# Transposes of the rows two slots ahead, moved behind the transposes of the relu outputs

### What is the reference?

```python
def _moe2_ref(x, w_gate, w_output_gate, w1, w2):     # 1536 tokens, D = 512, E = 8, F = 1024
    e_idx = np.argmax(x @ w_gate, axis=1)
    ...
    for e in range(E):
        mask = e_idx == e
        if not mask.any():
            continue
        h = np.maximum(x[mask] @ w1[e], 0.0)
        ye = h @ w2[e]
        out[mask] = gate_w[mask, None] * eom[mask, e, None] * ye
```

### Which lines change?

In the loop's turn the block with `turn_x`, its wait for the gathered rows, and the wait that stands behind it, move from behind layer 1 to behind `turn_h`. The four transposes of rows now follow the eight of relu outputs directly, and the low pass of layer 2 comes after both. The programs of the other engines stay as they were.

```diff
                             pe.wait_ge(xs_ready, s + 2)
                             pe.wait_ge(wsplit_lo, w1_split)
                             layer1(u + 1, half1)
-                            with pe.If(s + 2 < n):
-                                pe.wait_ge(x_in[(u + 2) % RING], s0 * (16 // RING) + ((u + 2) // RING * 16 + 16))
-                                turn_x((u + 2) % RING)
-                            pe.wait_ge(table_ready, 1)
                         pe.wait_ge(wsplit_lo, w2_split)
                         pe.wait_ge(y_sb, s + 1)
                         for f in range(FEC):
...
                             pe.wait_ge(relu_dve, s + 2)
                             pe.wait_ge(hs_ready, 2 * s + 2)
                             turn_h()
+                            with pe.If(s + 2 < n):
+                                pe.wait_ge(x_in[(u + 2) % RING], s0 * (16 // RING) + ((u + 2) // RING * 16 + 16))
+                                turn_x((u + 2) % RING)
+                            pe.wait_ge(table_ready, 1)
                         pe.wait_ge(hs_ready, 2 * s + 2)
                         for f in range(FEC):
                             ins = layer2(u, half2, hs_lo, f)
```

### Where does the old version spend its time?

One profiled execution on the slowest core, in us unless ns is written; L12 is line 12 of the kernel. 1 busy time (PEld: TensorE's weight loads), 2 busy tenths in 40 slices (PEclk: granted clock), 3 DMA queues, 4 the chain that ended last, 5 costly groups with the idle time before them and its releaser, 6 DMA issues.

```text
span 606.9 us, 9789 instructions
## 1 busy us (share of the span) xinstructions
PE 546.1 (90%) x2965; PEld 453.0 (75%) x2966; DVE 255.0 (42%) x535; ACT 263.0 (43%) x559; POOL 98.0 (16%) x193
## 2 busy tenths in 40 slices
PE   2799987999999999999999997068999999999993
PEld 2687875888888888888888886046888887888872
DVE  4556673445533224423223325639122238852110
ACT  3678874555644324434423326037132247742121
POOL 2444990000000000200000200220112111221001
PEclk9899998999999999999999999558999999999998
DMA  9999412233200000400000330379311119711000
GB/s 273 245 261 251 120 33 71 73 105 97 77 0 1 0 1 2 70 1 0 1 0 1 73 136 1 73 265 398 136 36 53 52 37 309 300 35 40 17 17 23
DMA packets 29532, 55.87 MB, mean 92 GB/s; under 512 B 3999, under 2 KB 11807, under 8 KB 29496
## 3 DMA queue, kind: packets, MB, share of 16 engines
q1 hardware_dynamic: 26136, 47.82, 26.9%
q0 software_dynamic: 3072, 7.15, 3.9%
q10 hardware_dynamic: 288, 0.44, 0.2%
HBM read 48.11 MB, written 7.14 MB: 91 GB/s over the span
## 4 chain that ended last, share of the span: by engine, by line
PE 82%; DVE 4%; DMA 3%; ACT 3%; issue 3%; SPq 2%; POOL 1%; DVEq 0%; ACTq 0%; POOLq 0%
PE bank L591 77%; PE bank L780 2%; DMA qd<-in_q 2%; DMA estage<-in_w 1%; SPq L327 1%; ACT bank L861 1%; PE bank L761 1%; ACT wexp L854 1%; PE bank L704 1%; PE bank L622 1%; DMA xg<-x_rows,gidx 1%; DVE wexp L1043 1%; DVE nmax L1056 0%; SPq L315 0%; ACT probT L881 0%
## 5 line engine op out<-in xcount | busy, mean ns | idle before, releaser
L591 PE MATMUL bank<-x_hl,win_hi 128*128 128x512 f32 x384 | 118.5, 390 | 0.0
L1222 DVE SCALAR_TENSOR_TENSOR hexp<-hexp,bank 128x512 f32<-128x512 f32 x48 | 33.0, 687 | 145.2 <-ACT hexp L955 145.2
L953 ACT ACTIVATE hexp<-bank 128x512 f32<-128x512 f32 x48 | 28.7, 597 | 129.0 <-PE bank L591 124.9
L591 PEld LDWEIGHTS bank<-x_hl,win_hi 128*128 128x128 f32 x384 | 71.9, 188 | 14.9
L591 PE MATMUL bank<-wexp,xs_hi 128*128 (+1 forms) x240 | 78.9, 411 | 3.4 <-DVE xs_lo L1043 1.4
L591 PE MATMUL bank<-wout_hi,g_hi 128*128 128x512 f32 x192 | 76.7, 399 | 4.8 <-DVE g_lo L1043 4.8
L591 PE MATMUL bank<-wout_lo,g_hi 128*128 128x512 f32 x192 | 75.3, 392 | 0.0
L591 PE MATMUL bank<-wout_hi,g_lo 128*128 128x512 f32 x192 | 75.3, 392 | 0.0
L591 PE MATMUL bank<-x_hl,win_lo 128*128 128x512 f32 x192 | 74.8, 389 | 0.0
L591 PE MATMUL bank<-wexp,hs_hi 128*128 x240 | 58.6, 396 | 1.7 <-ACT hs_hi L854 1.7
L591 PEld LDWEIGHTS bank<-wexp,xs_hi 128*128 128x128 f32 x240 | 47.0, 197 | 15.9 <-issue 3.0
(11 more groups left out here) (154 smaller groups left out, 793.5 us busy)
## 6 DMA issues: line engine op xcount, KB each, us to landing
estage<-in_w SPq DMA_DIRECT2D x40, 512.0 KB, 6.5
vW<-in_v SPq DMA_DIRECT2D x48, 96.0 KB, 6.6
stage<-in_w_in SPq DMA_DIRECT2D x16, 256.0 KB, 2.8
stage<-in_w_out SPq DMA_DIRECT2D x16, 256.0 KB, 2.6
kT<-in_k SPq DMA_DIRECT2D x8, 400.0 KB, 6.6
x_rows<-xrow SPq DMA_DIRECT2D x3, 1026.0 KB
qd<-in_q SPq DMA_DIRECT2D x8, 384.0 KB, 10.6
natv<-in_v SPq DMA_DIRECT2D x4, 768.0 KB, 11.0
```

Of the source, the lines that this page charges most:

```text
L591: return pe.matmul(o, l, r, start=start, stop=stop, skip_group_check=True)
L953: act.activation(hexp[:, F % 2, :], HB[F % 2][:, :], ACT.Relu, scale=-1.0).then_inc(h_neg, 1)
L1222: dve.scalar_tensor_tensor(out=hexp[:, F % 2, :], in0=hexp[:, F % 2, :], scalar=-1.0, in1=HB[F % 2][:, :], op0=ALU.add, op1=ALU.max).then_ ...
```

### How long did it take before?

| | us |
|---|---|
| median of 3 runs | 607.73 (607.11 to 609.5) |
| the profiled execution, its own time | 608.65 |
| its span in the trace | 606.9 |
| TensorE matmul busy in the span (PE) | 546.1 (90%) |
| VectorE busy (DVE) | 255.0 (42%) |
| ScalarE busy (ACT) | 263.0 (43%) |

### Did it help?

New time over old: 1.0278, so slower.

| | before | after |
|---|---|---|
| median of 6 runs, us | 609.51 (607.11 to 616.02) | 629.37 (622.93 to 630.3) |
| ratio to before, 95% interval | | 1.0278 (1.0241 to 1.0316) |
| span of the profiled execution, us | 606.9 | 627.3 |
| TensorE matmul busy in it, us | 546.1 | 554.7 |

The kernel became 2.8% slower; the interval is worth 14.7 to 19.3 us of 609.5. Every ratio here is taken from fast runs alone and is not the quotient of the two medians, which lie 19.9 us (3.3%) apart. TensorE has as many instructions as before (2,965 matmuls in both traces) and yet 8.6 us more busy time, 4.8 of them in the expert slots (windows 399:607 before and 403.7:627.3 after).

What follows compares the result with a forecast made beforehand. The prediction took TensorE as the limit in the expert slots. It summed 3.8 + 4.3 + 2 = 10.1 us, plus 0.7 for a lowered clock, to 618.5 us, between 613 and 623; chance of slower 0.91.

Steps and rivals of the forecast that it cites:

- nothing to gain on TensorE: Expert slots: the change takes no work away, and joining the transpose blocks saves no pause at the seam.
- The prediction's other side: Transpose/matmul seams cost 0.3 us more in each of 13 turns, splits have more slack: 605 us; chance of faster 0.04.
- the pauses: Layer 1 in two turns waits for later-split layer-1 weights: 3.8 us more in one, about 4.3 in the turn before.
- the relu two turns later: VectorE still lags by 3.9 us, its relu ending near 541.3 where TensorE wants it about 538.35; taken as 2 us.
- the clock: A lowered clock after two pauses of over 4 us could add a little: 0.7 us.
- the turns without weights to split: These stay even: the rows' parts need about 1.4 us and the low pass of layer 2 covers 2.09.

### Why was the prediction wrong?

**Main cause.** The kernel became 2.8% slower (1.0278, interval 1.0241 to 1.0316) because ScalarE and VectorE split the next expert's layer-1 weights behind the rows of slot s+2, and these rows now come out of TensorE 4.5 us later (their transposes start 4.51 us behind the end of layer 1, where they followed it directly). With the weights split ahead of the rows, and TensorE's new order kept, the loss was gone (ratio 0.9994, interval 0.9957 to 1.0031); with TensorE's old order, and the weights held until the transposes of the relu outputs were done, most of it was there (1.0289, interval 1.0213 to 1.0365; 13.2 of the 15.7 us that the expert slots lost). In the changed kernel's trace layer 1 waits 4.94 and 4.92 us for these weights, where it waited 0.40 and 0.71.
The Trainium skill says on its page "TensorE: Matmul & The Clock Gate" (section "Architectural detail: the array is 16× 32×32, not 1× 128×128") that ScalarE and VectorE work off their queues strictly in order. The trace agrees: ScalarE stood idle for 7.14 us in front of the rows' part while the weights came next in its program; with the weights put first, it split them right behind the relu, with no such wait.

**Right: nothing to gain on TensorE.** The prediction saw no pause at the seams that one block of 12 transposes would save. With the weights' split put first and TensorE's new order kept, the expert slots took 198.8 us against 197.4 before: no gain showed, and no loss beyond 1.4 us. The prediction's other side, 605 us because the seams would be saved, did not come.

**Right: the pauses.** The prediction held that the weights' split, standing behind the late rows, makes layer 1 start 3.8 us later in one turn and 4.3 us (given without a sum) in the turn before it, 8.1 us; the trace shows 4.21 (4.92 less 0.71) and 4.54 (4.94 less 0.40), 8.75 us. Most of the 0.4 us that 3.8 lacks is VectorE's lag: its first chunk of weights started 1.36 us behind ScalarE's (526.83 less 525.47), where the prediction took 0.98.

**Right: the relu two turns later, the size in part by luck.** The prediction let VectorE's late relu stall TensorE there. Its times gave 2.95 us (541.3 less 538.35); it took 2 of them because idle time on VectorE would absorb some, without a sum for it. TensorE waited 1.99 us.

**Wrong: the clock.** The prediction put 0.7 us on "a lowered clock after two pauses". This is the term that was mis-sized; it measured 4.5 us. In both layers 1 behind a pause the granted clock began at 0.50, 1.2 GHz, and the layers took 7.75 and 8.15 us instead of 5.68 and 5.70: 4.5 us. With 20 matmuls without use put into the two pauses, which stayed as long, the same layers took 5.69 and 5.70 us at a granted clock of 1.00, while the transfers ran on at 347 and 339 GB/s; so it is the idle time that lowers the clock. The Trainium skill describes this on the same page (section "HAM oscillation — how this bites in real kernels"): in its example a tile that has waited some microseconds for data starts at the lower clock, and each such wait pays anew. The trace agrees, with 2.07 us for one pause and 2.45 us for the other.
The kernel before had shown the price already, in its first two layers 1 (timeline of TensorE, then the granted clock, third number from the end, in two windows):

```profile
401.38 1.22 PE L591 MATMUL bank<-wexp,xs_hi 128*128 128x512 f32 x2 [1.41 <-DVE xs_lo L1043]
...
409.78 0.60 PE L761 MATMUL bank<-ident,xg 128*128 128x128 f32 x4
411.83 1.07 PE L780 MATMUL bank<-ident,hs 128*128 128x128 f32 x8 [1.45 <-DVE hs L1328]
413.72 0.85 PE L591 MATMUL bank<-wexp,xs_hi 128*128 x2 [0.83 <-issue]
...
420.97 0.60 PE L761 MATMUL bank<-ident,xg 128*128 128x128 f32 x4
...
414.00:416.00 2.00, 2.00 (x6) 1.57 (x6) 2.00 (x2) 2.00 (x4) 0.00 (x0) 0.55 1.06 389
416.00:418.00 2.00, 2.00 (x7) 1.55 (x6) 2.00 (x4) 2.00 (x3) 0.00 (x0) 0.60 1.06 397
```

The first came behind 18.32 us of idle time, four transposes and another 1.41 us; it began at a granted clock of 0.50 and took 8.40 us up to the next transposes (401.38 to 409.78), where others take 5.7 us. Ahead of the second, TensorE had been idle twice, 1.45 and 0.83 us, with eight transposes between, and the granted clock was 0.55 and 0.60; it took 7.25 us (413.72 to 420.97). So a slow start cost 2.7 and 1.55 us there; two like these come to far more than 0.7.

**Nearly right: the turns without weights to split.** The prediction had them stay even, because the rows' parts would be done under the low pass. In them the rows' parts end at 444.05 us in one turn and layer 1's first weight load follows at 444.39, 0.27 us after the load before it had ended, where in the kernel before the loads went on without a gap. Such a turn became 0.1 us longer (12.51 instead of 12.42 us from output to output); over some nine turns that is somewhat under 1 us.

**The sum.** 8.75 + 4.5 + 2.0 us are 15.3 of the 15.7 us that the expert slots lost (197.4 to 213.1); the longer quiet turns, and a first turn that was 0.7 us shorter for a reason that no run shows, leave the rest. With 4.5 us for the clock in place of 0.7 the prediction's own sum would have been 14.6 us and its time 622.3 us. 15.7 us on 607.73 are 623.4 us, just outside the range that ended at 623. The measured median of 629.37 us lies another 6 us above that: 1.8 us because the kernel before came to 609.51 in six runs instead of 607.73 in three, and 4.2 us that no run traces to the change, so their cause stays open. They are close to the 4.7 us by which the changed kernel's trace reached the slots late: the part ahead of the expert slots, with the same program, took 399.65 to 401.08 us in the traces of four kernels and 405.36 us in that of the changed one, and the runs of the kernel before spread from 607.11 to 616.02 us.

### What carries over to other kernels?

When a producer's step is moved back, look at what stands behind its consumer in the consumer's own program: work that needs nothing of the moved step waits with it, and here that work, not the rows, held up the next layer. Before moving such a step, put the consumers' independent work ahead of the wait. And price a pause of TensorE of several microseconds at its length plus the slow start behind it: here 4.9 us idle cost another 2.07 and 2.45 us.

### What did the runs show of the hardware?

The price of the slow start is not fixed. In the kernel with TensorE's old order and the weights held, pauses of 4.63 and 4.61 us were followed by layers of 8.39 and 7.08 us, so almost equal pauses cost 2.7 and 1.4 us. In the changed kernel a single idle stretch of 1.99 us, behind layers that had run without a gap, left the granted clock at 1.00; in the kernel before, idle stretches of 1.45 and 0.83 us with eight transposes between were followed by a granted clock of 0.55.
